# A chunked delta-rule recurrence: the Gram and query products joined into one product of 128 columns, in four parts a chunk

## The edit

The Gram and the query product of a chunk from the fourth on become one product for each pair and half: the keys are loaded as weights once, and keys and queries of the pair, side by side in `kq_sb`, pass as 128 columns. The product is made in four parts of four pairs, each filling one bank (banks 0 and 1 in turn). ScalarE scales the Gram columns of a part into `R`, then VectorE masks its query columns into `PT`, and both must be done before the bank's next part. TensorE's list has the parts early in the chunk, and its last delta product ahead of the right-hand product of the sixteen-row level, which no longer alternates with a query product. VectorE's list takes the first half of the state ahead of the sixteen-row level.

```diff
--- before.py
+++ after.py
@@ -380,10 +380,24 @@
 
 
         IN_SP = 5
+        NPART = 4
+        PART = NPAIR // NPART
+
+        def parts_done(n, j=NPART):
+            return 8 + NPART * (n - 4) + j if n >= 4 else 2 * n + 2
+
+        def part_heads(j):
+            return range(PART * j, PART * j + PART)
+
+        def part_of(tile, j):
+            return tile[:, PART * j:PART * j + PART]
+
+        def part_bank(j):
+            return bank[j % 2][:].rearrange("q (h w i) -> q h w i", w=2, i=CH)
 
         def gram_bank(n, p):
             first = ((0, 3), (4, 5), (0, 3), (4, 5))
-            return bank[first[n][p]] if n < 4 else bank[p]
+            return bank[first[n][p]]
 
         def query_bank(n, p):
             return bank[6] if n < 2 and p == 1 else bank[1] if n < 2 else bank[p]
@@ -489,7 +503,7 @@
                     first_down(2 * i + 1)
 
             def blocks_written(n, first, last):
-                sp.wait_ge(r_ok, 2 * n + 2)
+                sp.wait_ge(r_ok, parts_done(n))
                 for u in range(first, last):
                     rows, cols = slice(BS * u, BS * u + BS), slice(BS * (u % 4), BS * (u % 4) + BS)
                     sp.dma_start(gram_blocks[n % 2, u].rearrange("h j i -> j h i"), R[rows, n % NR, :, cols])\
@@ -890,10 +904,7 @@
 
             def gram_ready(n, p):
                 pe.wait_ge(k_in[n % NKQ], loads_of(n))
-                if n >= 4:
-                    pe.wait_ge(r_ok, 2 * n)
-                    pe.wait_ge(pt_ok, 2 * n - 1 + p)
-                elif n >= 2:
+                if n >= 2:
                     pe.wait_ge(r_ok, 2 * n - 2)
 
             def gram_head(n, h):
@@ -910,9 +921,7 @@
 
             def query_ready(n, p):
                 pe.wait_ge(q_in[n % NKQ], loads_of(n))
-                if n >= 4:
-                    pe.wait_ge(r_ok, 2 * n + p + 1)
-                elif n == 3:
+                if n == 3:
                     pe.wait_ge(pt_ok, 5 + p)
                 elif n == 2:
                     pe.wait_ge(r_ok, 5)
@@ -924,6 +933,18 @@
                 for a in HALVES:
                     last = mul(query_bank(n, h // NH)[half_rows(a), CH * (h % NH):CH * (h % NH) + CH], keys(n, a, 0, h), keys(n, a, 1, h))
                 return last
+
+            def keys_product(n, j):
+                if n >= NC:
+                    return
+                pe.wait_ge(k_in[n % NKQ], loads_of(n))
+                pe.wait_ge(q_in[n % NKQ], loads_of(n))
+                pe.wait_ge(r_ok, parts_done(n, j - 1))
+                pe.wait_ge(pt_ok, parts_done(n, j - 1))
+                for h in part_heads(j):
+                    for a in HALVES:
+                        last = mul(part_bank(j)[half_rows(a), h % PART], keys(n, a, 0, h), kq_sb[half_rows(CH - a), n % NKQ, :, h])
+                last.then_inc(r_mm, 1)
 
             def query_product(n, p):
                 query_ready(n, p)
@@ -1040,7 +1061,7 @@
                 return last
 
             def delta_ready(c, p):
-                pe.wait_ge(pt_ok, 2 * c + p + 1)
+                pe.wait_ge(pt_ok, parts_done(c, 2 * p + 2) if c >= 4 else 2 * c + p + 1)
                 pe.wait_ge(delta_ok, 2 * c + p + 1)
                 if c == 0:
                     pe.wait_ge(r_ok, 8)
@@ -1048,14 +1069,6 @@
                 if c >= 1:
                     pe.wait_ge(state_read, 2 * c + p - 1)
 
-            def gram0(c):
-                if c + 3 >= NC:
-                    return
-                gram_ready(c + 3, 0)
-                for i in range(NH):
-                    a = gram_head(c + 3, NH * 0 + i)
-                a.then_inc(r_mm, 1)
-
             def solve0(c):
                 solve_ready(c, 0)
                 for i in range(NH):
@@ -1067,14 +1080,6 @@
                 for i in range(NH):
                     a = solve_head(c, NH * 1 + i)
                 a.then_inc(f_mm, 1)
-
-            def gram1(c):
-                if c + 3 >= NC:
-                    return
-                gram_ready(c + 3, 1)
-                for i in range(NH):
-                    a = gram_head(c + 3, NH * 1 + i)
-                a.then_inc(r_mm, 1)
 
             def advance0(c):
                 if c + 1 >= NC:
@@ -1100,14 +1105,6 @@
                     a = left16_heads(i)
                 a.then_inc(z16_mm, 1)
 
-            def query0(c):
-                if c + 3 >= NC:
-                    return
-                query_ready(c + 3, 0)
-                for i in range(NH):
-                    a = query_head(c + 3, NH * 0 + i)
-                a.then_inc(p_mm, 1)
-
             def delta0(c):
                 delta_ready(c, 0)
                 for i in range(NH):
@@ -1135,14 +1132,6 @@
                 for i in range(NH):
                     a = left32_heads(i)
                 a.then_inc(z32_mm, 1)
-
-            def query1(c):
-                if c + 3 >= NC:
-                    return
-                query_ready(c + 3, 1)
-                for i in range(NH):
-                    a = query_head(c + 3, NH * 1 + i)
-                a.then_inc(p_mm, 1)
 
             def right32(c):
                 if c + 1 >= NC:
@@ -1203,21 +1192,6 @@
                 a.then_inc(read_mm, 1)
                 if c >= 1:
                     b.then_inc(state_read, 1)
-
-            def query1_with_right16(c):
-                if c + 3 < NC:
-                    query_ready(c + 3, 1)
-                if c + 1 < NC:
-                    pe.wait_ge(z16_ok, c + 2)
-                for i in range(NH):
-                    if c + 3 < NC:
-                        a = query_head(c + 3, NH * 1 + i)
-                    if c + 1 < NC:
-                        b = right16_heads(c + 1, i)
-                if c + 3 < NC:
-                    a.then_inc(p_mm, 1)
-                if c + 1 < NC:
-                    b.then_inc(y16_mm, 1)
 
             def gates_turned(c):
                 for p in range(NP):
@@ -1286,30 +1260,31 @@
             delta0(0)
             right16(0)
             delta1(0)
-            query0(0)
+            query_product(3, 0)
             left32(0)
-            query1(0)
+            query_product(3, 1)
             right32(0)
             for c in range(1, NC):
                 predict0(c)
+                keys_product(c + 3, 0)
                 gates_turned(c - 1)
-                gram0(c)
                 solve0_with_predict1(c)
-                gram1(c)
+                keys_product(c + 3, 1)
                 if c >= 2:
                     ranks(c - 2, 7, 320)
                 state0(c)
+                keys_product(c + 3, 2)
                 advance0_with_solve1(c)
+                keys_product(c + 3, 3)
                 delta0_with_state1(c)
                 left16(c)
                 gates_product(c - 1)
-                query0(c)
-                query1_with_right16(c)
                 delta1(c)
+                right16(c)
                 gates_back(c - 1)
                 if c + 3 >= NC:
-                    pe.wait_ge(r_ok, 2 * NC)
-                    pe.wait_ge(pt_ok, 2 * NC)
+                    pe.wait_ge(r_ok, parts_done(NC - 1))
+                    pe.wait_ge(pt_ok, parts_done(NC - 1))
                     keep_warm(2, 0)
                 left32(c)
                 advance1(c)
@@ -1540,6 +1515,15 @@
                                           scale=minus_gain[:, n, h:h + 1])
                 last.then_inc(r_ok, 1)
 
+            def part_scaled(n, j):
+                if n >= NC:
+                    return
+                act.wait_ge(gain_ok, n + 1)
+                act.wait_ge(r_mm, parts_done(n, j + 1))
+                for h in part_heads(j):
+                    last = act.activation(R[:, n % NR, h, :], part_bank(j)[:, h % PART, 0], ACT.Copy, scale=minus_gain[:, n, h:h + 1])
+                last.then_inc(r_ok, 1)
+
             def blocks_written(n):
                 act.wait_ge(r_ok, 2 * n + 2)
                 for u in range(NU // 2):
@@ -1563,7 +1547,7 @@
 
 
             def level16_rows(n):
-                act.wait_ge(r_ok, 2 * n + 2)
+                act.wait_ge(r_ok, parts_done(n))
                 if n >= 1:
                     act.wait_ge(z16_mm, n)
                 for v in range(4):
@@ -1671,21 +1655,22 @@
             for c in range(1, NC):
                 if c + 5 < NC:
                     load_kt(c + 5, 0)
+                part_scaled(c + 3, 0)
                 if c + 4 < NC:
                     squares(c + 4)
                 if c >= 1:
                     gates_taken(c - 1)
                 if c + 2 < NC:
                     load_vt(c + 2, 0)
-                if c + 3 < NC:
-                    gram_scaled(c + 3, 0)
-                    gram_scaled(c + 3, 1)
+                part_scaled(c + 3, 1)
                 if c + 5 < NC:
                     load_kt(c + 5, 1)
                 if c + 1 < NC:
                     values(c + 1, 0)
                 if c + 2 < NC:
                     load_vt(c + 2, 1)
+                part_scaled(c + 3, 2)
```

(22 more changed lines are left out.)

## The computation

```python
def _attn_ref(q, k, v, beta):                       # B, H, S, D = 4, 8, 768, 48
    k_n = k / (np.linalg.norm(k, axis=-1, keepdims=True) + 1e-06)
    state = np.zeros((B, H, D, D), dtype=np.float32)
    y = np.zeros_like(q)
    for t in range(S):
        kt, vt, bt = (k_n[:, :, t], v[:, :, t], beta[:, :, t, None])
        y[:, :, t] = np.einsum('bhd,bhde->bhe', q[:, :, t], state)
        v_old = np.einsum('bhde,bhd->bhe', state, kt)
        state = state + bt[:, :, :, None] * np.einsum('bhd,bhe->bhde', kt, vt - v_old)
    return y
...
    # y, as 3072 rows of 384, goes through a top-1 mixture of 8 experts (384-1024-384,
    # with an output gate), and then through a dense mixture of 4 such experts
```

## Where the time went without the edit

| | before |
|---|---|
| median of 3 runs | 1385.28 us (1379.84 to 1386.29) |
| profiled execution | 1382.3 us, span 1380.5 us |
| TensorE busy over the span | 1306.2 us (95%) |
| VectorE / ScalarE / GpSimd busy | 1002.0 / 347.4 / 407.3 us |
| granted TensorE clock, mean | 0.985 |
| recurrence, about 60 to 260 us: one chunk (140.50 to 161.60 us) | 21.10 us; TensorE busy 18.25, VectorE 15.85, ScalarE 12.85 us |

### One profiled run, no edit

The page is one execution under the profiler, slowest core; times in us unless marked ns, Lnnn a source line. Parts: engine busy times, 40 slices in busy tenths (PEclk is TensorE's granted clock), DMA queues, the critical chain, the costliest instruction groups (busy, mean ns, idle before and its releaser), DMA issues.

```text
span 1380.5 us, 34219 instructions
## 1 busy us (share of the span) xinstructions
PE 1306.2 (95%) x12713; PEld 1192.2 (86%) x12714; DVE 1002.0 (73%) x1866; ACT 347.4 (25%) x849; POOL 407.3 (30%) x564
## 2 busy tenths in 40 slices
PE   6788888789999999989999999999999999999996
PEld 6777887778998989878999999999999999999996
DVE  5778787466656666688787777777777777777775
ACT  4557665421111011141112111112111112111110
POOL 2113231152633344663211213131212213131325
PEclk8999999899999999999999999999999999999998
DMA  8756554452323330100000000000000000000003
GB/s 187 148 118 149 131 135 112 137 173 87 119 106 115 115 110 25 41 13 12 13 23 11 23 12 23 12 23 11 11 23 11 23 11 23 11 23 11 12 23 114
DMA packets 101967, 85.55 MB, mean 62 GB/s; under 512 B 57520, under 2 KB 93488, under 8 KB 101872
## 3 DMA queue, kind: packets, MB, share of 16 engines
q1 hardware_dynamic: 77520, 44.57, 13.2%
q10 hardware_dynamic: 21280, 29.94, 7.0%
q0 software_dynamic: 3072, 9.71, 1.9%
HBM read 68.01 MB, written 16.18 MB: 61 GB/s over the span
## 4 chain that ended last, share of the span: by engine, by line
PE 87%; DVE 5%; issue 3%; DMA 1%; POOL 1%; ACT 1%; ACTq 0%; POOLq 0%; DVEq 0%; SPq 0%
PE bank L1329 24%; PE bank L1331 24%; PE bank L1330 24%; PE bank L869 10%; PE bank L1365 2%; PE bank L1032 1%; POOL out_dram L863 1%; PE bank L1038 1%; PE bank L1336 1%; DVE sums L2255 1%; PE bank L1226 1%; DVE Y L1914 0%; DVE x_mixed L2242 0%; DVE X L1917 0%; DMA gram_blocks<-R 0%
## 5 line engine op out<-in xcount | busy, mean ns | idle before, releaser
L2270 DVE SCALAR_TENSOR_TENSOR y_all<-bank,aux_all,y_all 128x384 f32<-128x384 f32 x360 | 217.9, 615 | 102.6 <-PE bank L1331 100.4
L2255 DVE TENSOR_TENSOR sums<-bank,sums 128x512 f32<-128x512 f32 x336 | 223.6, 688 | 58.9 <-PE bank L1331 45.8
L1778 ACT ACTIVATE gTh<-sums 128x512 fp32r<-128x512 f32 x192 | 110.9, 625 | 614.4 <-PE bank L1331 610.6
L1329 PE MATMUL bank<-v2h,gTh 128*128 128x384 f32 x768 | 257.4, 335 | 1.4 <-DVE y_all L2270 0.7
L1331 PE MATMUL bank<-v2h,gTl 128*128 128x384 f32 x768 | 257.3, 335 | 0.0
L1330 PE MATMUL bank<-v2l,gTh 128*128 128x384 f32 x768 | 257.0, 335 | 0.0
L701 POOL TENSOR_TENSOR w_split_sb<-w_raw,w_split_sb 128x384 fp32r<-128x384 f32 (+1 forms) x98 | 110.3, 1170 | 155.3 <-ACT w_split_sb L1732 143.5
L1329 PEld LDWEIGHTS bank<-v2h,gTh 128*128 128x128 f32 x768 | 144.2, 188 | 3.9 <-DVE y_all L2270 1.0
L1330 PEld LDWEIGHTS bank<-v2l,gTh 128*128 128x128 f32 x768 | 144.2, 188 | 1.8
L1331 PEld LDWEIGHTS bank<-v2h,gTl 128*128 128x128 f32 x768 | 144.2, 188 | 0.0
L2259 DVE SCALAR_TENSOR_TENSOR gTl<-sums,gTh 128x512 fp32r<-128x512 f32 x192 | 139.6, 768 | 4.7 <-ACT gTh L1778 1.5
(11 more groups left out here) (248 smaller groups left out, 2612.6 us busy)
## 6 DMA issues: line engine op xcount, KB each, us to landing
w_raw<-in_moe_w_dram ACTq DMA_DIRECT2D x13, 1536.0 KB, 6.9
xs_in<-x_rows SPq DMA_DIRECT2D x31, 203.0 KB, 2.4
v_raw<-in_moe_w_dram SPq DMA_DIRECT2D x15, 384.0 KB, 3.1
kq_sb<-in_kq_dram SPq DMA_DIRECT2D x28, 192.0 KB, 4.0
vt_sb<-in_vt_dram ACTq DMA_DIRECT2D x20, 192.0 KB
vA_raw<-in_moe_w_dram SPq DMA_DIRECT2D x15, 256.0 KB, 2.6
kq_sb<-in_kq_dram SPq DMA_DIRECT2D x14, 256.0 KB, 4.8
x_rows<-zeros SPq DMA_DIRECT2D x15, 203.0 KB, 3.3
```

The costliest lines, as they stand in the source:

```text
L1329: pe.matmul(dst, lh, rh, start=first, stop=False)
L1778: act.activation(sum_place(gTh, k), sums[:, SUM_TILE[k]], ACT.Relu).then_inc(g_hi, 1)
L2255: dve.tensor_tensor(out_, x, y, ALU.add).then_inc(sum_ok, 1)
L2270: dve.scalar_tensor_tensor(out=a, in0=src, scalar=share, in1=a, op0=ALU.mult, op1=ALU.add).then_inc(acc_ok, 1)
```

## Measured

The kernel now needs 1.9% more time.

The changed kernel takes 1410.36 us (median of 4 runs, 1405.45 to 1412.51) where the kernel before takes 1383.97 us on the same chip: a ratio of 1.0189, with a 95% interval of 1.0151 to 1.0227. It is 26 us slower; 1387 us was forecast, with 1399 us as the upper end.

A forecast was written before the change was run, and what follows sets the result against it. The prediction took TensorE as the engine in series over about eight recurrence chunks of roughly 20 us. Costs of 12 us less some 10 us recovered from gaps gave +2 us: 1387 us, range 1373 to 1399.

The forecast's parts named there:

- the terms: Recurrence, per chunk: about 0.7 us more product time and 0.93 us lost cover, against 1.2 us recovered from TensorE's gaps.
- The rival named for a slower end: Recurrence: the parts wait for ScalarE's evacuation and TensorE's gaps stay, 1398 us; slower by over 0.5% had chance 0.35.
- The cover lost by the last delta product: Sixteen-row level: the product had covered 0.93 us of VectorE's addition and transpose; placed ahead, it covers nothing.
- The gain from instruction supply: TensorE in the recurrence: a tenth fewer instructions and wide products between dense ones recover 1.2 us a chunk, some 10 us.
- gaps without a visible cause: TensorE gaps waiting for nothing the profile shows: 14.8% of 47 us, about 3 us a chunk, read as instruction supply.
- 12 us of costs: Recurrence: added product time and lost cover together, about 1.5 us a chunk over about eight chunks.
- The wider parts: TensorE's joined products: 282 ns per 128-column instruction against 226 ns for 64; four parts take 3.4 to 3.6 us.
- the estimated 0.7 us a chunk of columns: TensorE: four parts take 3.4 to 3.6 us where 2.85 us stood, the second query product having run beside another.

## Looking back

### Why the prediction was wrong

The main cause of the measured loss, 26 us, is a wait that the prediction did not have: TensorE's first joined part of each chunk waits for that chunk's queries, which are loaded too late for it. With TensorE's and VectorE's orders set back as they were before, issuing these loads early in place of late took the ratio to the kernel before from 1.0237 to 1.0059, 25 us. With the orders of the change the same move gave back only 9 us, 1.0189 to 1.0123, as the orders then are the next limit. The forecast was 1387 us, with no more than 1399 us likely, and the kernel took 1410 us.

**The step that failed: the terms were sums of work on TensorE, and none was for the operands of the product that was moved.** The query product stood at the end of a chunk and now needs its queries near the start, some 12 us sooner by position. SyncE's list was not changed, and there the loads of the next chunk's queries stand behind eight block writes, which themselves wait for the last part to be evacuated. So the parts of one chunk, the writes, the loads and the parts of the next chunk form a loop: 10.9 us from the first part's start to the last one evacuated, 5.0 us of writes, 2.9 us to the last query load, 5.4 us until the product starts. That is 24.1 us a chunk, where a chunk had taken about 20 us, and the first of these stretches had been 5.7 us, counted from the first Gram product. TensorE idled for 23.1 us in sum ahead of the eight first parts. With the loads issued first all but one of these gaps closed. With the loads left late and the orders set back (VectorE's sixteen-row level ahead again, TensorE's last delta product behind the right-hand product) the ratio was 1.0237 (1.0201 to 1.0273): what these two orders cost can't be gained back as long as this loop stands.

**The rival named for a slower end was the wrong one.** It had the parts wait for ScalarE's evacuation, at 1398 us. In the changed kernel TensorE's parts waited 0.7 us in all for a mask of VectorE, and no wait of theirs is put down to ScalarE. VectorE's wait for ScalarE is there, 27.4 us in sum, but it is a consequence: with the first mask moved behind five substitution steps it fell to 7.2 us and the kernel took 1414 us, and with the loads first it fell to 7.7 us without being touched. The evacuation does count in another way, since the block writes wait for the last of it.

**The cover lost by the last delta product was near in size, and hidden.** The prediction had 0.93 us a chunk for it, since the product no longer runs while VectorE adds and transposes the sixteen-row level. With the loads first and VectorE's order set back, putting the product behind again took the ratio from 1.0104 to 1.0059, 6 us over the chunks. In the changed kernel as it is this doesn't show, because TensorE waits for the loads anyway. VectorE's own new order had no term in the prediction; setting it back gave 1.0104 for 1.0123, 3 us that lie within the intervals.

**The gain from instruction supply was mis-sized.** The prediction counted on 10 us back from gaps without a visible cause, by a tenth fewer instructions and by wide products between the dense ones. TensorE's longest waits of that kind, 60 to 250 us, kernel before (PE are the matmuls, PEld the weight loads; rows picked from the view):

```profile
PEld bank L869 <- issue: 21.6, 44, 2.1
PE bank L869 <- issue: 10.1, 14, 2.0
PEld bank L1032 <- issue: 8.2, 6, 2.5
PE bank L1032 <- issue: 7.1, 5, 2.3
PEld bank L1038 <- issue: 5.5, 5, 1.8
PE bank L1038 <- issue: 4.9, 5, 1.7
```

and with the joined parts, early loads and both orders restored:

```profile
PEld bank L880 <- issue: 17.5, 34, 1.9
PE bank L880 <- issue: 7.5, 10, 1.8
PEld bank L1056 <- issue: 7.3, 5, 4.2
PEld bank L1050 <- issue: 6.2, 8, 2.3
PE bank L1056 <- issue: 6.2, 4, 4.0
PE bank L1050 <- issue: 3.7, 3, 2.2
```

The weight loads sum to 35.3 and, with two more rows of 1.4 us, 33.8 us; the matmuls to 22.1 and 17.4 us. That is 1.5 or 4.7 us, not 10. With the joined products split in two, at twice their instructions, the kernel took 1405.4 us where it took 1403.4 us joined, which is inside the intervals. The trace has instruction fetches in a queue of their own, 67 packets before and 63 after, and the Trainium skill, "Runtime: NRT & Kernel Launch", section "Instruction fetch mechanics", says of the fetch at a block's boundary that it is "mostly hidden". The small response to four fetches fewer agrees with that; no run here shows what the remaining gaps are. The missing wait is so not the only step that failed: with the early loads the kernel still took 1403 us, above the upper end of the range. Some 17 us of loss were left in it, where the prediction had 12 us of costs less 10 us of gain.

**The wider parts cost what was estimated, at most.** A joined product took 286 ns, and 273 ns with the loads first, where the estimate used 282 ns. With early loads and both orders restored 0.59% (0.37 to 0.81) is left, about 8 us. Three things may be in it, and they weren't separated: the estimated 0.7 us a chunk of columns that no longer run beside another product, 5.6 us in eight chunks; the early loads themselves, which cost 4 us in the kernel before; and VectorE's four masks of 0.42 us in place of two of 0.64 us.

**What wasn't in the prediction and made the loop dearer: the clock.** The windows of the changed kernel, a gap, the 4 us behind it and the 4 us after those (us, busy time and count of TensorE's matmuls, its weight loads, VectorE, ScalarE and GpSimd, granted clock, DMA share, GB/s):

```profile
134.92:138.92 4.00, 0.00 (x0) 0.03 (x1) 1.18 (x8) 1.77 (x8) 1.55 (x5) 1.00 0.80 151
138.92:142.90 3.98, 3.98 (x66) 3.32 (x70) 1.34 (x7) 2.41 (x7) 0.00 (x0) 0.58 0.31 62
143.26:147.00 3.74, 3.74 (x121) 3.55 (x117) 3.25 (x12) 2.58 (x12) 0.00 (x0) 1.00 0.34 101
```

TensorE did nothing for 4 us, and its granted clock then was 0.58 over the next 4 us, mostly the 1.2 GHz level, before it stood at 1.00, the 2.4 GHz level. Behind the gaps of 1.82 and 1.87 us it was 0.65 and 0.63 over the next 4 us as well. A part took 1.97 us behind the longest gap and 1.09 us behind the short ones. The Trainium skill, "TensorE: Matmul & The Clock Gate", section "HAM oscillation — how this bites in real kernels", describes a wait for a load in every round of a loop after which each round starts cold; the trace agrees, with 0.58 behind the gap of 4.5 us. The parts lie inside the loop, so a slow clock lengthens the loop itself. From the first part's start to the block writes it took 9.56 us behind the gap of 1.19 us and 11.12 us behind the one of 5.70 us:

```profile
65.51:75.07 9.56, 8.82 (x290) 8.04 (x290) 7.58 (x24) 6.86 (x27) 0.19 (x1) 1.00 0.46 97
90.54:101.66 11.12, 10.94 (x293) 9.95 (x296) 7.47 (x26) 6.86 (x27) 1.67 (x2) 0.79 0.30 83
```

That also fits the kernel with the two orders undone and late loads. Its gaps were 3.2 to 6.3 us from the second first part on, its mean granted clock from 60 to 250 us was 0.88, where the changed kernel had 0.92 and the kernel before 0.98, and in its median it was slower than the changed kernel. That the clock is why it was slower wasn't tested.

Not settled: why the reordered loads cost 4 us in the kernel before, what the gaps without a visible cause are, and how the last 8 us divide. The loads were the binding limit; half of the loss and more stays when they alone are mended, since the next limit, TensorE and VectorE taking turns at the sixteen-row level, stands only some 9 us behind.

### What to carry to other kernels

When a product is moved earlier, follow each of its operands back to the queue that issues its load, and write down what stands ahead of it there: a list of transfers in order can close a loop through an engine that the change never names. The stretches of such a loop always sum to the period, so the sum proves nothing; look whether each stretch starts on what the one before it ended with, and whether the engines stand idle ahead of it. If so, the costs of other parts of the change are hidden: here two orders that were worth 9 us with the loads early gave nothing back with the loads late. Mend the binding wait first and only then price the rest.

### What the runs showed of the hardware

- A gap of 4 to 6 us on TensorE cost more than its own length: the granted clock was 0.50 to 0.58 over the next 4 us, and the same part took up to 1.97 us in place of 1.09 us. Behind gaps of 1.8 and 1.9 us it was 0.65 and 0.63.
- In the changed kernel the waits for loads show on TensorE's rows as "issue", without a releaser; only the chain of waits named the transfer. With the loads early and both orders restored, a wait of 1.09 us ahead of a first part was put down to the transfer by name. VectorE's wait, two engines further on, was shown in full and put down to ScalarE, which had itself only just been fed.
- Three of the four 192 KB loads of a chunk issued about 14 us earlier, ahead of eight writes of 16 KB, made the kernel before 0.28% slower (0.10 to 0.45%).
